# Two estimates of the second FFN moved behind the last Silu

### Which function is being tuned?

```python
x = mix(x, softmax(weight_gen))            # 7 taps, 8 heads
h = x @ w_in1;  g = h / (1 + exp(-h))      # Silu, d_ff = 2048
x = g @ w_out1
h = x @ w_in2
P = a[0] + a[1]*h + a[2]*h*h + a[3]*h*h*h
Q = 1 + abs(b[0])*abs(h) + abs(b[1])*h*h
out = (P / (Q + 1e-6)) @ w_out2
```

### What was edited?

It acts in the turns 5 to 7 of the last block's `body`, where `late(b - 1)` holds, on ScalarE (first two hunks) and VectorE (third). ScalarE's estimates of block NB-2's steps 3 and 4 go from turn 5 to turn 6, behind the last block's last Silu. VectorE's refinements of the two go from turn 5 to turn 6, their divisions from turn 6 to turn 7.

```diff
@@ ScalarE, body(b)
-                    if i % 2 == 1 and not (late(b - 1) and i == STEPS - 1):
+                    if late(b - 1) and i == STEPS - 2:
+                        silu(b, STEPS - 1)
+                        estimate([(b - 1, STEPS - 5), (b - 1, STEPS - 4)])
+                    elif i % 2 == 1 and not (late(b - 1) and i >= STEPS - 3):
                         estimate(pair(b - 1, i - 1))
...
                     elif only1(b - 1) and i == 1:
                         pass
+                    elif late(b - 1) and i == STEPS - 2:
+                        pass
                     elif i < STEPS - 1 and have(b):
                         silu(b, i + 1)
@@ VectorE, body(b)
-                    if late(b - 1) and i == STEPS - 1:
-                        pass
+                    if late(b - 1) and i >= STEPS - 3:
+                        steps = [(b - 1, STEPS - 5), (b - 1, STEPS - 4)]
+                        if i == STEPS - 2:
+                            for step in steps:
+                                refine_start(*step)
+                            for step in steps:
+                                refine_end(*step)
+                        elif i == STEPS - 1:
+                            for step in steps:
+                                divide(*step)
                     elif i % 2 == 1:
```

### Where does the old version spend its time?

How to read it: one execution, slowest core, us unless ns; L and a number is a source line. 1 busy time by engine, 2 the same in 40 slices (tenths; PEclk the granted TensorE clock), 3 DMA queues, 4 the chain that set the end, 5 groups by cost and what they waited for, 6 DMA issues and landing times.

```text
span 1316.7 us, 18267 instructions
## 1 busy us (share of the span) xinstructions
PE 1296.6 (98%) x6942; PEld 1181.7 (90%) x6942; DVE 1182.6 (90%) x1138; ACT 1016.6 (77%) x1024; POOL 9.1 (1%) x16
## 2 busy tenths in 40 slices
PE   9989999999999999999999999999999999999996
PEld 7879999999999999999999999999999999999886
DVE  8996998989989899898999989899898989987997
ACT  3586887777787877877877877877877878878995
POOL 0000000000000000000000000000000000000010
PEclk9999999999999999999999999999999999999998
DMA  9200000000000001000000000000000000000042
GB/s 279 73 31 0 1 13 30 12 30 0 12 30 12 30 0 38 4 12 30 12 30 0 12 30 12 30 0 12 30 12 30 12 30 0 12 0 13 1 80 56
DMA packets 12241, 34.56 MB, mean 26 GB/s; under 512 B 1342, under 2 KB 5694, under 8 KB 11836
## 3 DMA queue, kind: packets, MB, share of 16 engines
q1 hardware_dynamic: 11212, 30.60, 7.0%
q0 software_dynamic: 1008, 3.67, 1.5%
HBM read 24.31 MB, written 6.29 MB: 23 GB/s over the span
## 4 chain that ended last, share of the span: by engine, by line
PE 90%; ACT 5%; DVE 2%; issue 1%; DMA 0%; SPq 0%; ACTq 0%; DVEq 0%
PE y L400 46%; PE h L389 41%; ACT inv L618 1%; ACT den L610 1%; ACT num L596 1%; ACT g L578 0%; PE h L362 0%; PE y L362 0%; ACT sq L586 0%; ACT wout L603 0%; DMA late_g<-in_x_dram 0%; DVE late_g L816 0%; PE y L389 0%; PE y L419 0%; PE y L424 0%
## 5 line engine op out<-in xcount | busy, mean ns | idle before, releaser
L400 PE MATMUL y<-wout,g 128*128 128x192 f32 x2048 | 353.5, 326 | 0.0
L400 PEld LDWEIGHTS y<-wout,g 128*128 128x128 f32 x2048 | 338.1, 190 | 8.8
L400 PE MATMUL y<-wout,num 128*128 128x192 f32 x1920 | 333.9, 328 | 6.5 <-DVE num L798 4.1
L400 PEld LDWEIGHTS y<-wout,num 128*128 128x128 f32 x1920 | 317.6, 191 | 7.4 <-DVE num L798 4.4
L578 ACT ACTIVATE g<-h 128x1024 f32<-128x1024 f32 x128 | 131.4, 1027 | 172.6 <-PE h L389 162.0
L757 DVE TENSOR_TENSOR num<-num,sq 128x1024 f32<-128x1024 f32 x128 | 156.6, 1223 | 66.9 <-ACT num L596 66.9
L389 PE MATMUL h<-x_a_hi,win_a_hi 128*128 128x512 f32 x504 | 176.6, 432 | 7.1 <-ACT g L578 5.8
L781 DVE SCALAR_TENSOR_TENSOR den<-den,inv 128x1024 f32<-128x1024 f32 x127 | 150.1, 1220 | 31.3 <-ACT inv L623 31.3
L586 ACT ACTIVATE sq<-h 128x1024 f32<-128x1024 f32 x124 | 126.6, 1021 | 58.1 <-PE h L389 57.6
L774 DVE SCALAR_TENSOR_TENSOR den<-sq,babs,den 128x1024 f32<-128x1024 f32 x128 | 163.7, 1279 | 3.4 <-ACT den L610 3.0
L389 PE MATMUL h<-x_a_hi,win_a_lo 128*128 128x512 f32 x504 | 156.8, 392 | 0.0
(11 more groups left out here) (103 smaller groups left out, 1095.0 us busy)
## 6 DMA issues: line engine op xcount, KB each, us to landing
late_g<-in_x_dram SPq DMA_DIRECT2D x14, 960.0 KB, 4.7
out_dram<-y2s SPq DMA_DIRECT2D x15, 384.0 KB, 2.4
wout<-num POOLq DMA_DIRECT2D x6, 512.0 KB, 4.5
late_g<-in_weight_gen_dram SPq DMA_DIRECT2D x1, 1568.0 KB, 12.0
wout<-in_moe_w_out_dram SPq DMA_DIRECT2D x4, 384.0 KB, 7.3
wout<-in_moe_w_out_dram SPq DMA_DIRECT2D x1, 1536.0 KB, 22.4
num<-in_moe_w_in_dram SPq DMA_DIRECT2D x4, 256.0 KB, 6.7
num<-in_moe_w_in_dram SPq DMA_DIRECT2D x8, 128.0 KB, 6.7
```

What stands on the lines that cost most here:

```text
L400: last = nc.tensor.matmul(y[:, j // 2, (j % 2) * D:(j % 2 + 1) * D], g[:, q * NT + j * P:q * NT + (j + 1) * P], wout[n][:, f, :], start=(f ...
```

### What were the times without the change?

| what | value |
|---|---|
| time, median of 3 runs | 1320.04 us (1319.6 to 1320.35) |
| profiled execution, its own time | 1318.54 us |
| its span in the trace | 1316.7 us |
| TensorE matmul busy | 1296.6 us (98%) |
| TensorE weight load busy (overlaps) | 1181.7 us (90%) |
| VectorE busy | 1182.6 us (90%) |
| ScalarE busy | 1016.6 us (77%) |

### What was expected?

ScalarE and VectorE were taken to set the pace, with VectorE nearly full. Its refinements, step 6's operations and divisions (4.7, 3.5 and 2.47 us) delay the tail by 5.7 to 6.2 us, giving 1326.0 us, range 1324.5 to 1327.2.

### Faster or slower?

About level: a run takes 0.39% more time than it did.

The changed kernel takes 1324.04 us (median of 7 runs, 1322.18 to 1325.85) against 1319.04 us before (7 runs, 1317.53 to 1320.35). The ratio is 1.0039 with a 95% interval of 1.003 to 1.0049, which is some 5.1 us (0.0039 x 1319.04): slower. (A ratio, and a difference worked out from it, can deviate a little from what two medians give.) Its profiled execution took 1324.04 us.

A forecast was written before the change was run, and what follows sets the result against it.

The forecast's parts named there:

- the tail follows the first square one to one: Last block to the end: ScalarE is busy without a gap until about 1292, so a later square moves the end.
- the savings would not pay: From the change to the end: two table loads (1.28 us each) and TensorE's 1.20 us Silu wait bring nothing by themselves.
- the split, the first square and the whole tail behind them follow 5.7 to 6.2 us later: Last block: VectorE's later refinement of step 5 delays split, first square and tail by 5.7 to 6.2 us.
- the same sum: VectorE: refinements from 1235.3 to 1235.8, then 4.7, 3.5 and 2.47 us, put step 5's refinement at 1246.0 to 1246.5.
- The shift of some 6.0 us: At the split, first square and tail: the forecast delay of 5.7 to 6.2 us.
- The strongest way not to be slower: VectorE's backlog made good before the split, only ScalarE's half microsecond counting: 1320.6 us; chance of within 0.2%: 0.06.

### Why the prediction had the mechanism right and the time too high

Forecast were 1326.0 us with a range of 1324.5 to 1327.2; the changed kernel took 1324.04 us. The change makes the kernel slower because it leaves VectorE idle just where VectorE sets the pace. Before, VectorE refined steps 3 and 4 in a gap that it had anyway; the estimates now come behind the last Silu, so VectorE idles 2.94 and 4.43 us where it had idled 1.18 and 0.73, and does that work later, in front of work that the last block waits for. Step 5's refinement starts 5.4 us later than before, and so do the split (VectorE's part of preparing the last block's input to its second FFN), the last block's first square on ScalarE and VectorE's last operation. With those refinements and divisions cut to an eighth of their columns, step 5's refinement was late by 2.0 us instead of 5.4, and the kernel was 2.6 us slower than before instead of 5.1; in the rest, ScalarE's late work and TensorE's slower matmuls come last. With VectorE's part of the change alone, the estimates where they were, it still was 5.0 us slower (ratio 1.0038), and with ScalarE's part alone 9.1 us.

**That the tail follows the first square one to one held.** It was argued from ScalarE's being busy without a gap behind it. In the changed kernel and four variants of it the first square was late by 2.7 to 9.0 us, and VectorE's last operation by the same amount to 0.02 us.

**That the savings would not pay held.** The prediction gave nothing for two table loads (1.28 us each) and TensorE's wait of 1.20 us for a Silu, since VectorE's path does not hold them. They went away, and ScalarE stands idle instead: 3.37 us for TensorE's transposes and 1.40 us for the first product of the last block's second FFN.

**The step that was mis-sized: "the split, the first square and the whole tail behind them follow 5.7 to 6.2 us later".** It was 5.37 (5.42 at step 5's refinement, for which the same sum stood), counted in both traces from the same VectorE row ahead of the change. The last Silu was put 1.2 to 1.7 us earlier than before and came 1.7 us earlier, at the early end; the refinements were put at 1235.3 to 1235.8 and started at 1235.26 (1235.18 in the changed kernel's own trace, which lies 0.08 us ahead). The four refinements took 4.55 us from start to start and not the 4.7 of twice their busy time, the two divisions 2.39 and not 2.47: a busy length overlaps with the next operation by some 0.08 us. Against the middle of the forecast the start of the refinements makes 0.3 us, these lengths 0.2. Each is small, and all point the same way. The table load cost what the trace of before had for it: 1.31 us from the Silu's end to the first estimate. The Trainium skill, in "ScalarE: Activation LUTs", section "What ACT_TABLE_LOAD costs", gives about 1.28 us for the load and about 1.38 us more for a drain; the trace agrees with the load of 1.28 us and shows no drain of that size between the rows.

**The base made up about half of the miss.** The shift of some 6.0 us was added to 1320.04 us, the median of three runs; seven runs gave 1319.04 and fifteen others 1318.71. Of the 1.96 us between 1326.0 and 1324.04, 1.00 is the base, 0.6 the shift at the square, and the rest lies in the spread of the runs. From a base of 1319.04 the same forecast would have been 1325.0 with a range of 1323.5 to 1326.2, and the measured time would lie in it; with the measured shift of 5.4 it is 1324.4, as measured within half a microsecond. And a range 2.7 us wide was narrow for a kernel whose own runs lie between 1322.18 and 1325.85.

**What the prediction did not see:** it had ScalarE finish its own work near 1251 and wait only for the split. ScalarE finished at 1253.29, because TensorE's first output product of block NB-2 waits for step 6's numerator (step 6's hidden tile is the same PSUM tile as the product's result), VectorE made that 3 us later, and the transposes for the last block's second FFN stood behind it. TensorE waited 4.11 us there. With the transposes moved ahead of that product the time stayed (1.0042 against 1.0039) and the first square did not move by 0.01 us: in the changed kernel this way ran beside VectorE's and was just shorter, the split holding the first product for 0.31 and 0.27 us more. That the split still came last, as the sum had it, was by so small a margin luck. How much would be left if the split alone came early was not tried; by these two waits the square would have been some 4.8 us late (5.37 less 0.58, an estimate), since both ways hang on the same VectorE queue.

**The strongest way not to be slower**, a backlog made good before the split, did not come about: from 1235.18 to the split VectorE has no gap in which to make it good.

### What carries over to other kernels?

Work that an engine does in its idle gap is free only in that gap. Before moving a producer (here ScalarE's estimates, to save table loads) behind something else, look at what its consumer would do in the meantime: where the consumer's queue runs in order and it is the one that the end waits for, its added idle time can be paid in full, as here (5.46 us idle, 5.42 us late), and moving its instructions back as well only lessens the loss (here from 9.0 to 5.4 us).

For the size of a shift, add start-to-start distances instead of busy lengths, count both traces from a common row ahead of the change, and take the base from as many runs as there are: with a difference of 0.4% a median of three can be off by a fifth of it.

### What did the runs show of the hardware?

TensorE's clock fell after some waits of a few microseconds and made them dearer. The windows view of the changed kernel (window, length, busy time and instructions of PE, PEld, DVE, ACT and POOL, granted clock, DMA share, GB/s):

```profile
1239.40:1243.50 4.10, 0.01 (x1) 0.04 (x1) 4.10 (x5) 3.84 (x6) 0.00 (x0) 1.00 0.00 0
1243.50:1248.00 4.50, 4.50 (x18) 4.48 (x19) 4.47 (x4) 1.83 (x2) 0.00 (x0) 0.62 0.02 5
1248.00:1250.00 2.00, 2.00 (x17) 2.00 (x15) 1.97 (x3) 1.25 (x4) 0.00 (x0) 1.00 0.00 0
```

TensorE idled 4.1 us, and in the 4.5 us of work behind it the granted clock was 0.62 on average, that is at its lower level of 1.2 GHz for most of it; sixteen matmuls took 4.52 us and not 2.76. With ScalarE's part of the change alone it idled 7.82 us and the granted clock was 0.50 in the 4.3 us behind that. The Trainium skill, in "TensorE: Matmul & The Clock Gate", section "What's actually happening", says that the clock is throttled by default and that activity releases it; these windows agree. The fall came behind the wait and was not what held the square in the changed kernel, where the split ended last. In two variants the square came later than the split's shift by 0.8 and 0.9 us: with the short refinements, where TensorE's slow matmuls came last (granted clock 0.66 from 1241.4 to 1246.4), and with VectorE's part alone, where the six matmuls behind the 1.98 us wait were slow (0.63).

Not every wait of one length did this. Near the end sixteen matmuls, the same in every kernel, followed a wait of 2.4 us; the first row here is of the kernel before (granted clock 1.00), the second of the kernel with the transposes first (0.62):

```profile
1298.28 2.87 PE L400 MATMUL y<-wout,num 128*128 128x192 f32 x16 [2.41 <-DVE num L796]
1304.87 4.55 PE L400 MATMUL y<-wout,num 128*128 128x192 f32 x16 [2.42 <-DVE num L801]
```

They were fast in the kernel before and in the changed kernel and slow in the four variants, one execution of each; what made the difference is not shown.

The last 32 matmuls, the same work in every kernel, took 6.86 to 8.06 us in the six profiles, at granted clocks of 0.79 to 0.67, with TensorE waiting 2.4 to 4.1 us just before them; the longest of the six is the changed kernel's and the shortest that of VectorE's part alone:

```profile
1310.57 8.06 PE L400 MATMUL y<-wout,num 128*128 128x192 f32 x32 [4.12 <-DVE num L803]
1310.54 6.86 PE L400 MATMUL y<-wout,num 128*128 128x192 f32 x32 [2.65 <-DVE num L798]
```

A microsecond of difference between two executions can thus come from the last product alone. In these profiles its length accounts, to within 0.1 us, for the whole difference between the shift of VectorE's last row and the shift of the end.
